# A float32 convolution and two-matrix MLP: each tile in two phases instead of interleaved chunk pairs, with single output sums

## What was changed

- TensorE takes all 16 chunks of a tile through the first matrix on row halves (now with a ring of six hidden banks), and only then all through the second, on all 128 rows: 48 products into `out_a`, 32 into `out_b`. There is one bank for each sum, and no copies and additions of partial sums. The turned output is read from the bank.
- `g_high` and `g_low` hold all 16 chunks; the turned input's high and low parts have one buffer, not two.
- Each processor's order follows: VectorE does four convolution operations among the chunks and nine after them; rounding, splitting and moving of the next input come after the chunks, in two parts.
- The first matrix is loaded in contiguous column pieces, so the chunks are taken in another order (`chunk_of`); the halo in two transfers and one of zeros. The first half tile takes the first slot of three chunk pairs before the slots that wait for moved rows, and there are 15 warm-up products, not 26.

```diff
-    H_RING, G_RING = 4, 8
+    H_RING, FULL_RING = 6, 6
...
-    EVAC = 3
-    SHIFT, EXP, SUM, SCALE = 5, 7, 8, 9
-    TURN_X, ROUND_X, SPLIT_X = 8, 9, 9
...
-    CONV_AT = [1, 1, 1, 0, 1, 1, 1, 1] + [0] * 8
-    NEXT_AT = [0] * 10 + [1] * 6
...
+    NEXT_CONV = 9
+    CONV_AT = [0, 0, 0, 0, 0, 1, 0, 1, 0, 1, 0, 1, 0, 0, 0, 0]
+    TAKE_OUT = 3
+    CONV_AT_0 = [1] * 8 + [2, 2, 1] + [0] * 5
+    TURN_0, SPLIT_0, ROUND_0 = 11, 13, 13
+    NEXT_AT_0 = [0] * 12 + [1, 1, 1, 2]
+    NEXT_CONV_0 = 4
+    CONV_AT_1 = [0, 0, 0, 1, 0, 0, 0, 1, 0, 0, 0, 1, 0, 0, 0, 1]
+    SHIFT_1 = 13
+    NEXT_CONV_1 = 5
+    CONV_AT_2 = [0] * 4 + [1] * 8 + [0] * 4
...
+    ROUND_OUT_AT_0 = {3: 1, 7: 2, 11: 3}
+    SPLIT_OUT_AT_0 = {1: 0, 5: 1, 9: 2, 13: 3}
+    WARM_AFTER, WARM_PRODUCTS = 4, 15
+    def chunk_of(j):
+        return j // PIECE * PIECE + j % 2 * (PIECE // 2) + j % PIECE // 2
...
-        x_high = [sb(f"x_high{b}", [P, 4, N], F32R) for b in range(2)]
-        x_low = [sb(f"x_low{b}", [P, 4, N], F32R) for b in range(2)]
-
-        g_full = sb("g_full", [P, G_RING, N])
-        g_high = sb("g_high", [P, G_RING, N], F32R)
-        g_low = sb("g_low", [P, G_RING, N], F32R)
-
-        part_a = sb("part_a", [P, N])
-        part_b = sb("part_b", [P, N])
-        sum_a = sb("sum_a", [P, N])
-        sum_b = sb("sum_b", [P, N])
+        x_high = sb("x_high", [P, 4, N], F32R)
+        x_low = sb("x_low", [P, 4, N], F32R)
+        g_full = sb("g_full", [P, FULL_RING, N])
+        g_high = sb("g_high", [P, CH, N], F32R)
+        g_low = sb("g_low", [P, CH, N], F32R)
         rem_rows = sb("rem_rows", [P, ROWS, DM])
         rows_out = [sb(f"rows_out{b}", [P, ROWS, DQ]) for b in range(2)]
 
         h_bank = [bank(f"h_bank{b}") for b in range(H_RING)]
-        out_a = [bank(f"out_a{b}") for b in range(2)]
-        out_b = [bank(f"out_b{b}") for b in range(2)]
-
-        w_in_loaded = [sem(f"w_in_loaded{n}") for n in range(PIECES)]
+        out_a = bank("out_a")
+        out_b = bank("out_b")
...
+        def load_w_in(queue, n, r):
+            cols = slice(n * 2 * IN_PIECE + r * IN_PIECE, n * 2 * IN_PIECE + (r + 1) * IN_PIECE)
+            for slot, rows in enumerate((w_in_main[ROW_HALVES[r], cols], w_in_main[ROW_HALVES[1 - r], cols], w_in_rem_rows[:, cols])):
+                queue.dma_start(w_in_raw[ROW_HALVES[r], slot, n * IN_PIECE:(n + 1) * IN_PIECE], rows).then_inc(w_in_loaded[n][r], 16)
+        def swap_halves(queue, x, n, r, moved):
+            queue.dma_start(x[ROW_HALVES[r], X_SWAPPED, n].bitcast(F32), x[ROW_HALVES[1 - r], X_MAIN, n].bitcast(F32)
+                            ).then_inc(moved, 16)
+        def move_rem(queue, x, n, r, moved):
+            queue.dma_start(x[ROW_HALVES[r], X_REM_TWICE, n].bitcast(F32), x[r::2, X_REM, n].bitcast(F32)
+                            ).then_inc(moved, 16)
...
+            sp.dma_start(x_win[0][8:P, 0:HALO], x_lanes[7:P - 1, RUN_D - HALO:]).then_inc(halo_loaded, 16)
+            sp.dma_start(x_win[0][1:8, 0:HALO], x_lanes[0:7, RUN_D - HALO:]).then_inc(halo_loaded, 16)
+            load_w_in(sp, 1, 0)
+            sp.wait_ge(zeros_set, 1)
+            sp.wait_ge(halo_loaded, 32)
+            sp.dma_start(x_win[0][0::BATCH_L, 0:HALO], zeros[0:P // BATCH_L, 0:HALO]).then_inc(x_loaded[0], 16)
+            for n in (2, 3):
+                for r in range(2):
+                    load_w_in(sp, n, r)
...
+            def hidden_banks(p, n):
+                return [h_bank[(2 * p + r) % H_RING][:, n] for r in range(2)]
+            def slot_by_high(p, slot, n):
 
                 cols = slice(p * P, (p + 1) * P)
...
+                for w in (w_in_high, w_in_low):
+                    for rows, h in zip(ROW_HALVES, hidden_banks(p, n)):
+                        nc.tensor.matmul(h, w[rows, slot, cols], x_high[rows, X_SLOTS[slot], n],
+                                         start=slot == 0 and w is w_in_high, stop=False)
+            def slot_by_low(p, slot, n):
+                cols = slice(p * P, (p + 1) * P)
+                last = slot == SLOTS - 1
+                for rows, h in zip(ROW_HALVES, hidden_banks(p, n)):
+                    done = nc.tensor.matmul(h, w_in_high[rows, slot, cols], x_low[rows, X_SLOTS[slot], n], start=False, stop=last)
+                    if last:
+                        done.then_inc(h_ready, 1)
+            def wait_x(unit, slot, low):
+                if slot == 0:
+                    pe.wait_ge(x_low_ready if low else x_high_ready, unit * 2 + 1)
+                if slot == 1:
+                    pe.wait_ge(low_swapped if low else high_swapped, unit * MOVED + MOVED)
+                if slot == 2:
+                    pe.wait_ge(low_rem_moved if low else high_rem_moved, unit * MOVED + MOVED)
+            def first_products(unit, n, pairs=range(CHUNK_PAIRS)):
+                for p in pairs:
+                    if 2 * p >= H_RING:
+                        pe.wait_ge(g_high_ready, unit * CH + (2 * p + 2 - H_RING))
+                    for slot in range(SLOTS):
+                        if p == 0:
+                            wait_x(unit, slot, False)
+                        slot_by_high(p, slot, n)
+                    for slot in range(SLOTS):
+                        if p == 0:
+                            wait_x(unit, slot, True)
+                        slot_by_low(p, slot, n)
+            def sums_main(unit, n, hidden=range(CH), tile=None, last_part=True):
+                for j in hidden:
+                    c = chunk_of(j)
+                    start, stop = j == 0, j == CH - 1
+                    pe.wait_ge(g_low_ready, unit * CH + (j + 1))
+                    if start and tile is not None:
+                        pe.wait_ge(sums_turned, tile * 2 - 1)
+                    nc.tensor.matmul(out_a[:, n], w_out_high[:, c, :], g_high[:, j, n], start=start, stop=False)
+                    nc.tensor.matmul(out_a[:, n], w_out_low[:, c, :], g_high[:, j, n], start=False, stop=False)
+                    done = nc.tensor.matmul(out_a[:, n], w_out_high[:, c, :], g_low[:, j, n], start=False, stop=stop)
                     if stop and last_part:
...
+                        done.then_inc(sums_ready, 1)
+            def sums_rem(n, hidden=range(CH), tile=None, last_part=True):
+                for j in hidden:
+                    c = chunk_of(j)
+                    start, stop = j == 0, j == CH - 1
+                    if start and tile is not None:
+                        pe.wait_ge(sums_turned, tile * 2)
+                    nc.tensor.matmul(out_b[:, n], w_out_rem[:, c, :], g_high[:, j, n], start=start, stop=False)
+                    done = nc.tensor.matmul(out_b[:, n], w_out_rem[:, c, :], g_low[:, j, n], start=False, stop=stop)
                     if stop and last_part:
-                        last_b.then_inc(sums_ready, 1)
+                        done.then_inc(sums_ready, 1)
 
             def unit_0():
-                for p in range(CHUNK_PAIRS):
+                early = range(H_RING // 2)
+                for p in early:
                     if p % 2 == 0:
-
                         pe.wait_ge(w_in_split[p // 2], 16)
...
+                    if p == 0:
+                        wait_x(0, 0, False)
+                    slot_by_high(p, 0, LEFT)
+                wait_x(0, 0, True)
+                for p in early:
+                    slot_by_low(p, 0, LEFT)
+                for slot in range(1, SLOTS):
+                    wait_x(0, slot, False)
+                    for p in early:
+                        slot_by_high(p, slot, LEFT)
+                for slot in range(1, SLOTS):
+                    wait_x(0, slot, True)
+                    for p in early:
+                        slot_by_low(p, slot, LEFT)
+                first_products(0, LEFT, range(3, 4))
+                for n in range(PIECES):
+                    if n in (1, 2):
+                        pe.wait_ge(w_in_split[n + 1], 16)
+                        first_products(0, LEFT, range(2 * n + 2, 2 * n + 4))
+                    pe.wait_ge(w_out_split[n], 16)
+                    pe.wait_ge(w_out_rem_split, n + 1)
+                    piece = range(n * PIECE, (n + 1) * PIECE)
+                    sums_main(0, LEFT, piece, last_part=False)
+                    sums_rem(LEFT, piece, last_part=False)
 
             def pair(i):
-                t = i * 2
-                unit_steps(t + 1, t, 0, WHOLE, X_MOVES * i + 2 * X_MOVES, (t, t - 1, WHOLE, True))
-                unit_steps(t + 2, t + 1, 1, WHOLE, X_MOVES * i + X_MOVES, (t + 1, t, WHOLE, True))
+                sums_rem(WHOLE, tile=i * 2 - 1)
+                first_products(i * 2 + 1, WHOLE)
+                sums_main(i * 2 + 1, WHOLE, tile=i * 2)
+                sums_rem(WHOLE, tile=i * 2)
+                first_products(i * 2 + 2, WHOLE)
+                sums_main(i * 2 + 2, WHOLE, tile=i * 2 + 1)
...
-            unit_steps(1, 0, 0, RIGHT, 2 * X_MOVES, (0, 0, LEFT, False), taken=False)
```

(214 more changed lines are left out.)

224 lines of the change are left out of this document (50 added, 174 removed).

## The program it belongs to

```python
def _attn_ref(x, weight_gen):                      # x [4, 4096, 192], weight_gen [4, 4096, 8, 7]
    B, S, D = x.shape
    H, K = (weight_gen.shape[2], weight_gen.shape[3])
    group = D // H
    w = np.exp(weight_gen - np.max(weight_gen, axis=-1, keepdims=True))
    w = w / (np.sum(w, axis=-1, keepdims=True) + 1e-09)
    x_pad = np.concatenate([np.zeros((B, K - 1, D), dtype=np.float32), x], axis=1)
    idx = np.arange(S)[:, None] + np.arange(K)[None, :]
    x_unf = x_pad[:, idx, :].reshape(B, S, K, H, group)
    return np.einsum('bshk,bskhg->bshg', w, x_unf).reshape(B, S, D)

def reference(...):                                # w_in [192, 2048], w_out [2048, 192]
    x = _attn_ref(x, weight_gen).reshape(B * S, D) # 16384 tokens
    h = x @ w_in
    return (h / (1 + np.exp(-h))) @ w_out
```

## The kernel as it stood

| what | value |
|---|---|
| time, median of three runs | 1192.91 us (1192.44 to 1193.62) |
| the profiled execution's own time, and its span | 1191.73 us, 1189.9 us |
| TensorE busy (matmul) | 1150.1 us, 97% |
| TensorE weight load | 998.0 us, 84% |
| VectorE busy | 905.4 us, 76% |
| ScalarE busy | 659.8 us, 55% |
| chain that ended last | PE 93%, DVE 2%, DMA 2%, ACT 2% |
| 300 to 664 us: TensorE busy, granted clock | 361.8 of 364 us, 1.00 |
| 20 to 40 us: TensorE busy, granted clock | 16.06 of 20 us, 0.74 |
| 60 to 100 us: TensorE busy, granted clock | 35.55 of 40 us, 0.91 |

### One profiled run, no edit

One profiled execution on the slowest core, in us unless ns is written; L12 is line 12 of the kernel. 1 busy time (PEld: TensorE's weight loads), 2 busy tenths in 40 slices (PEclk: granted clock), 3 DMA queues, 4 the chain that ended last, 5 costly groups with the idle time before them and its releaser, 6 DMA issues.

```text
span 1189.9 us, 25364 instructions
## 1 busy us (share of the span) xinstructions
PE 1150.1 (97%) x10058; PEld 998.0 (84%) x10058; DVE 905.4 (76%) x1326; ACT 659.8 (55%) x1225; POOL 13.2 (1%) x20
## 2 busy tenths in 40 slices
PE   3889999999999999999999999999999999999997
PEld 2879999988888788887888799999888878888886
DVE  4788878778787787878778787786878778787752
ACT  3664656555565554656555465654656555565553
POOL 2100000000000000000000000000000000000000
PEclk9889999999999999999999999999999999999999
DMA  8412221111221112221111221112221112220110
GB/s 202 99 55 75 69 75 51 57 51 55 75 68 59 50 50 63 68 76 46 62 50 55 77 68 58 50 50 64 68 75 50 58 45 60 75 68 32 32 50 15
DMA packets 39110, 74.49 MB, mean 63 GB/s; under 512 B 6256, under 2 KB 14048, under 8 KB 39008
## 3 DMA queue, kind: packets, MB, share of 16 engines
q1 hardware_dynamic: 34992, 67.64, 18.7%
q0 software_dynamic: 2688, 4.20, 1.9%
q10 hardware_dynamic: 1328, 1.05, 0.3%
HBM read 24.10 MB, written 12.58 MB: 31 GB/s over the span
## 4 chain that ended last, share of the span: by engine, by line
PE 93%; DVE 2%; DMA 2%; ACT 2%; SPq 1%; issue 1%; ACTq 0%
PE h_bank L342 15%; PE h_bank L352 15%; PE h_bank L344 15%; PE out_a L369 10%; PE out_b L380 10%; PE out_a L373 10%; PE out_b L382 10%; PE out_a L371 10%; DMA w_in_raw<-in_w_in_rem 1%; DVE conv L598 1%; DVE g_low L620 0%; SPq L223 0%; DMA x_low<-x_low 0%; SPq L225 0%; DVE term L593 0%
## 5 line engine op out<-in xcount | busy, mean ns | idle before, releaser
L452 ACT ACTIVATE g_full<-h_bank 128x512 f32<-128x512 f32 (+1 forms) x528 | 311.9, 591 | 470.3 <-PE h_bank L352 469.5
L620 DVE TENSOR_TENSOR g_low<-g_full,g_high 128x512 fp32r<-128x512 f32 (+1 forms) x528 | 352.6, 668 | 255.9 <-ACT g_high L453 255.3
L342 PE MATMUL h_bank<-x_high,w_in_high 64*128 64x512 f32 (+1 forms) x1584 | 338.7, 389 | 14.7 <-issue 7.2
L344 PE MATMUL h_bank<-x_high,w_in_low 64*128 64x512 f32 (+1 forms) x1584 | 337.2, 387 | 0.0
L453 ACT ACTIVATE g_high<-h_bank 128x512 fp32r<-128x512 f32 (+1 forms) x528 | 313.4, 594 | 0.0
L352 PE MATMUL h_bank<-x_low,w_in_high 64*128 64x512 f32 (+1 forms) x1584 | 245.8, 387 | 3.0 <-DMA x_low<-x_low 3.0
L382 PE MATMUL out_b<-g_low,w_out_rem 64*128 64x512 f32 (+1 forms) x1056 | 243.9, 385 | 0.0
L380 PE MATMUL out_b<-g_high,w_out_rem 64*128 64x512 f32 (+1 forms) x1056 | 243.8, 385 | 0.0
L373 PE MATMUL out_a<-g_low,w_out_high 64*128 64x512 f32 (+1 forms) x1056 | 243.6, 385 | 0.0
L371 PE MATMUL out_a<-g_high,w_out_low 64*128 64x512 f32 (+1 forms) x1056 | 243.6, 385 | 0.0
L369 PE MATMUL out_a<-g_high,w_out_high 64*128 64x512 f32 (+1 forms) x1056 | 243.6, 385 | 0.0
(11 more groups left out here) (47 smaller groups left out, 402.4 us busy)
## 6 DMA issues: line engine op xcount, KB each, us to landing
x_win<-in_x_lanes SPq DMA_DIRECT2D x31, 528.0 KB, 3.4
x_high<-x_high SPq DMA_DIRECT2D x124, 128.0 KB, 2.7
x_low<-x_low SPq DMA_DIRECT2D x124, 128.0 KB, 3.0
out_lanes<-rows_out SPq DMA_DIRECT2D x32, 384.0 KB, 2.3
gen<-in_gen_lanes SPq DMA_DIRECT2D x16, 224.0 KB, 3.9
w_in_low<-w_in_raw POOLq DMA_DIRECT2D x4, 384.0 KB, 5.1
w_out_raw<-in_w_out_main POOLq DMA_DIRECT2D x4, 256.0 KB, 5.9
w_out_low<-w_out_raw POOLq DMA_DIRECT2D x4, 256.0 KB, 5.2
```

Of the source, the lines that this page charges most:

```text
L342: nc.tensor.matmul(h[r], w_in_high[rows, slot, cols], xh[rows, x_slot, n], start=slot == 0, stop=False)
L344: nc.tensor.matmul(h[r], w_in_low[rows, slot, cols], xh[rows, x_slot, n], start=False, stop=False)
L452: nc.scalar.activation(g_full[:, c % G_RING, n], h, ACT.Silu)
L620: nc.vector.tensor_tensor(g_low[:, s, n], g_full[:, s, n], g_high[:, s, n].bitcast(F32), ALU.subtract).then_inc(g_low_ready, 1)
```

## Timing with the edit

Run time stayed within half a per cent, down by 0.31%.

The kernel after the change took 1189.15 us (median; 1187.44 to 1190.87), the kernel before 1193.03 us in the same comparison (1191.54 to 1195.98). The ratio is 0.9969, 95% interval 0.9961 to 0.9977: faster by 3.9 us, where 15 us had been forecast. The two profiled spans are 1189.9 and 1189.1 us; the profiled execution of after was its slowest, 1190.87 us.

What follows compares the result with a forecast made beforehand. The prediction took TensorE to bound the kernel where the change acts (361.8 of 364 us busy). From 1192.9 us it took 12 for cheaper products, 2 for the end and 1 for the start: 1178 us, range 1158 to 1197.

Steps and rivals of the forecast that it cites:

- Full-row products cheaper by 0.005 us, 12 us in all: Second matrix on TensorE: 80 full-row products a tile, each 0.005 us cheaper than a half-row step, about 12 us over 32 tiles.
- Grouping the chunks costs nothing: First-matrix phase: taking all 16 chunks together should not starve TensorE; ScalarE and VectorE keep up, six banks absorb the rest.
- The strongest other way: Full-row products no faster, each tile's switch to grouped chunks waits 0.5 us for ScalarE or VectorE: 1206 us; slower given 0.17.
- The start, 1 us: Kernel start: first slots of three pairs done early cover much of the 3.0 us wait for moved halves; counted as 1 us.
- The end, 2 us: Last tile: dropping the second sums removes copies standing between the products and the store, saving about 2 us.

## Review

### Why the prediction was right in direction and wrong in size

The forecast was 1178 us, 15 us faster; 1189.15 us was measured, 3.9 us faster. The main cause of the outcome is that the sum of large terms nearly cancels. Changing between row halves and all rows twice a tile costs 12 us; the cheaper loop jumps give back 7.6 us, the start 3.2 us in the profile, and the end 1.9 us. The cheaper products that were to carry the gain give nothing. That the change still came out faster is luck: it rests on the 7.6 us of cheaper jumps, which the prediction did not count. With the jump alone moved behind half-row steps the kernel took 1194.58 us, slower than the kernel before (1192.18 us beside it).

- **Full-row products cheaper by 0.005 us, 12 us in all: wrong, and the step that failed.** The prediction took the price of a full-row product from warm-up products, 0.227 us apart, against 0.2321 us for a step of two products on row halves. Measured, 45 full-row products with changing weights took 10.47 us, 0.2327 us each, exactly as 45 half-row steps in the same tile. The term was worth 0 us, not 12. With the second matrix put back on halves, and the phases kept, the kernel took 1189.03 us, and the tile was even shorter, 35.33 us instead of 35.73. The warm-up products differ in that they reload one set of weights and work on zeros; which of the two makes them 5 ns shorter is open. The Trainium skill, "TensorE: Matmul & The Clock Gate", section "Back-to-back issue gap", gives N/2.4 + 2.5 ns as the gap of an isolated product; for 512 columns that makes an estimate of 215.8 ns, and the page measures about 131 ns in a stream of weight loads and products. The trace agrees with neither: it has 232.7 ns for float32r products with a weight load each, and the measurement decides.
- **Grouping the chunks costs nothing: right about ScalarE and VectorE, but a term was missing.** TensorE never ran short of chunks in a steady tile. But each change between row halves and all rows takes 0.20 us more, 60 times, 12 us. With no change of rows (the second matrix on halves) the gaps vanished at the same borders; with two more changes a tile the tile grew from 35.73 to 36.12 us and the kernel took 1204.56 us. The Trainium skill, "TensorEngine Tiling (Array Packing)", section "Key Properties", says "Mode switching requires drain"; the trace cannot show a drain as such but agrees that a switch has a price: the two distances between starts at each change are 0.31 to 0.34 us instead of 0.23.
- **The strongest other way (no cheaper product, half a microsecond of waiting for ScalarE or VectorE a tile, 1206 us) had the size right and the reason wrong:** it is 0.4 us a tile, and TensorE waits for nobody. It was balanced by a term that the prediction had not counted, the loop jumps.
- **Not seen at all: the loop jumps.** TensorE's loop jumps back every four tiles. Before the change that cost 1.3 to 2.0 us a time, in the profile only as 7.2 us of "issue" on one line, and the time by which the steady tiles exceed their median was 9.8 us in all. After it, it is 2.2 us. Writing out the loop in the kernel before removed the gaps and took it to 1185.55 us, ratio 0.9925. Moving the jump in the kernel after from behind full-row products to behind half-row steps brought 1.2 to 1.6 us a time back, and the kernel to 1194.58 us. With the run of full-row products ahead of the jump cut from 48 to 24, the excess was 6.7 us, though the loop held the same products. So what makes the jump cheap is where it stands: behind a long run of full-row products, which take the same time with half the instructions. That the supply of instructions runs ahead there is the natural reading, but only the dependence was measured.
- **The start, 1 us: too small, and for the wrong reason.** The early first slots did not cover the wait for moved rows, which grew to 8.2 us: the first product starts 6.7 us earlier, but the rows arrived at 29.32 us, before at 27.27. The new order of the loads is what delays them: with the old order back they came at 27.43 us. The gain came mostly at 60 to 80 us, where TensorE had 2.5 us less idle time and its granted clock was 1.00 and not 0.85; the half clock of the start now falls in good part on a wait (20 to 30 us: busy for 1.54 us at 0.59). It was 3.2 us in one profile and 4.6 in another (second whole tile at 110.94 and 109.51 us, against 114.14). With the load order put back alone the kernel took 1189.28 us against 1188.24, with overlapping intervals, and the second whole tile began at 109.28 us, so the loads are not the source. What remains is the order of the first tiles' work on VectorE and ScalarE, the early first slots and the moving of tile 1's input in smaller pieces; which of them it is stays open.
- **The end, 2 us: right.** The copies and additions of the second sums are gone, and from the last product to the end it is 4.4 us instead of 6.3.

### What to carry to other kernels

At float32r with 512 columns, a product on all rows and two side by side on row halves took the same time (0.2327 us), so joining halves saves instructions and banks but no time; count each change between the two as 0.2 us, and keep a kernel in one of them, or change rarely. Read step times as distances between starts over dozens of steps of the same kind and data, never from busy time or from warm-up products. Put TensorE's loop jump behind its longest stretch with few instructions per microsecond, or write the loop out, and look for "issue" waits that return once per iteration.

### What the runs showed of the hardware that was not expected

- Changing between row halves and all rows cost TensorE 0.10 us before the first product and 0.10 us before the second, either way, whatever is waited for.
- The price of a backward jump on TensorE followed the density of instructions ahead of it, and for how long it lasted: 0.1 to 0.7 us behind 48 full-row products (11 us), 1.0 to 1.3 us behind 24 of them, 1.2 to 1.6 us behind 72 half-row steps, 1.3 to 2.0 us where both matrices are on halves. Once it was 4.0 us there, of which 1.6 came from half a clock (0.51 from 677.5 to 681.0 us) right behind the gap. The instruction queue's transfers fell from 94 to 70 with the change.
- The profile names the last semaphore as the releaser of a wait that is really the jump: 1.40 us were put down to a VectorE result that had been there for 12 us.
